# Two small attention tensors allocated ahead of x

**Profile.** One profiled execution on the slowest core, in us unless ns is written; L12 is line 12 of the kernel. 1 busy time (PEld: TensorE's weight loads), 2 busy tenths in 40 slices (PEclk: granted clock), 3 DMA queues, 4 the chain that ended last, 5 costly groups with the idle time before them and its releaser, 6 DMA issues.

```text
span 901.1 us, 15793 instructions
## 1 busy us (share of the span) xinstructions
PE 883.6 (98%) x5565; PEld 866.4 (96%) x5565; DVE 651.0 (72%) x1264; ACT 516.9 (57%) x1051; POOL 17.5 (2%) x81
## 2 busy tenths in 40 slices
PE   7989999999999999999999999999999999999997
PEld 7979999999999999999999999988999999999997
DVE  1687988873787894677995888973787894676773
ACT  3686755553655574555584655663666574656462
POOL 1121000000000000000000000000000000000000
PEclk9998999999999999999999999999999999999999
DMA  9983388787467583345583767889457485336285
GB/s 258 262 219 105 110 299 287 275 273 253 131 201 257 183 282 115 141 140 211 162 271 118 244 235 261 281 307 319 140 197 265 172 290 177 142 140 217 74 245 168
DMA packets 101805, 189.77 MB, mean 211 GB/s; under 512 B 6752, under 2 KB 56928, under 8 KB 101728
## 3 DMA queue, kind: packets, MB, share of 16 engines
q1 hardware_dynamic: 101728, 188.77, 63.8%
HBM read 146.28 MB, written 42.47 MB: 209 GB/s over the span
## 4 chain that ended last, share of the span: by engine, by line
PE 91%; DVE 2%; DMA 2%; ACT 2%; issue 1%; SPq 1%; POOL 0%; ACTq 0%; POOLq 0%; DVEq 0%
PE bank L826 58%; PE bank L911 10%; PE bank L909 9%; PE bank L864 6%; PE bank L867 5%; PE bank L737 1%; DMA columns<-in_g_norm_dram 1%; DMA wo<-wo_dram 1%; PE bank L753 1%; DVE sum_sq L1246 1%; SPq L503 1%; PE bank L767 0%; ACT squares L980 0%; PE bank L724 0%; ACT x_hi L1040 0%
## 5 line engine op out<-in xcount | busy, mean ns | idle before, releaser
L826 PE MATMUL bank<-x_hi,w_hi 128*128 128x384 f32 x1008 | 343.0, 340 | 1.9 <-ACT kv L974 1.7
L826 PE MATMUL bank<-x_lo,w_hi 128*128 128x384 f32 x1008 | 341.7, 339 | 0.0
L826 PE MATMUL bank<-x_hi,w_lo 128*128 128x384 f32 x1008 | 341.4, 339 | 0.0
L826 PEld LDWEIGHTS bank<-x_hi,w_hi 128*128 128x128 f32 x1008 | 190.1, 189 | 5.0 <-issue 2.8
L826 PEld LDWEIGHTS bank<-x_lo,w_hi 128*128 128x128 f32 x1008 | 190.2, 189 | 2.1
L826 PEld LDWEIGHTS bank<-x_hi,w_lo 128*128 128x128 f32 x1008 | 190.1, 189 | 0.0
L1072 ACT ACTIVATE h_parts<-h 128x384 fp32r<-128x384 f32 x184 | 95.7, 523 | 81.9 <-PE bank L911 25.7
L1329 DVE TENSOR_TENSOR w_lo<-s_raw,w_hi 128x512 fp32r<-128x512 f32 x144 | 99.0, 687 | 49.2 <-ACT w_hi L1026 48.4
L1329 DVE TENSOR_TENSOR w_lo<-w_raw,w_hi 128x512 fp32r<-128x512 f32 (+1 forms) x144 | 79.7, 553 | 74.9 <-ACT w_hi L1026 74.9
L1370 DVE TENSOR_TENSOR h_parts<-h,h_parts 128x384 fp32r<-128x384 f32 x184 | 100.1, 553 | 22.2 <-ACT h_parts L1072 21.9
L1161 ACT ACTIVATE bank<-bank 128x384 f32<-128x384 f32 x72 | 34.2, 475 | 106.4 <-PE bank L826 106.4
(11 more groups left out here) (93 smaller groups left out, 857.9 us busy)
## 6 DMA issues: line engine op xcount, KB each, us to landing
wo<-wo_dram SPq DMA_DIRECT2D x60, 512.0 KB, 4.9
s_raw<-s_dram SPq DMA_DIRECT2D x48, 512.0 KB, 4.6
wo<-wo_sums_dram SPq DMA_DIRECT2D x48, 512.0 KB, 4.4
s_dram<-s_raw SPq DMA_DIRECT2D x24, 512.0 KB, 4.8
wo_dram<-wo SPq DMA_DIRECT2D x24, 512.0 KB, 5.1
wo_sums_dram<-h_parts SPq DMA_DIRECT2D x12, 1024.0 KB, 7.0
w_raw<-in_moe_w_a_dram SPq DMA_DIRECT2D x18, 512.0 KB, 3.7
w_raw<-in_moe_w_b_dram SPq DMA_DIRECT2D x18, 512.0 KB, 3.6
```

What stands on the lines that cost most here:

```text
L826: last = pe.matmul(to[:, 0:HT], w[:, u % 2, at, c, :], xx[:, i, c, :], start=(OPENS[i] and c == 0 and n_pass == 0), stop=(c == 1 and n_pas ...
```

**Timings so far.**

- time, median of 3: 901.95 us (900.7 to 902.12)
- profiled execution: 902.7 us, span 901.1 us
- TensorE matmul busy: 883.6 us (98%)
- VectorE busy: 651.0 us (72%)
- ScalarE busy: 516.9 us (57%)
- granted TensorE clock, mean: 0.994
- DMA: 189.77 MB, mean 211 GB/s

**Computes.**

```python
# q, k, v: (4, 8, 576, 64)
kv = np.einsum('bhsd,bhse->bhde', k, v)
out = np.einsum('bhsd,bhde->bhse', q, kv)
rms = np.sqrt(np.mean(out * out, axis=-1, keepdims=True) + 1e-06)
x = (out / rms * g_norm)            # transposed and reshaped to (2304, 512)
x = ((x @ w_a) * (x @ w_b)) @ w_out           # (512, 1536), (512, 1536), (1536, 512)
gate = 1.0 / (1.0 + np.exp(-(x @ w_gate)))
return (gate * (x @ w_val)) @ w_out2          # the second layer's own weights
```

**Patch.** The two tensors `sum_sq` and `half_mean`, each 2 x 8 float32 (64 bytes) in a partition, are allocated ahead of `x` where they were allocated behind `wo_raw`. No instruction is added, removed or reordered.

```diff
+        sum_sq = sb("sum_sq", [ROWS, 2, 2 * GROUP])
+        half_mean = sb("half_mean", [ROWS, 2, 2 * GROUP])
         x = sb("x", [P, KC, TOKENS])
         t_raw = sb("t_raw", [P, 3, 2, HT])
         w_raw = sb("w_raw", [P, 2, KC, 2 * P])
         s_raw = sb("s_raw", [P, 2, 4, 2, P])
         w_hi = sb("w_hi", [P, 2, 7, 2, P], F32R)
         w_lo = sb("w_lo", [P, 2, 7, 2, P], F32R)
         wo_raw = sb("wo_raw", [P, 2, D])
-        sum_sq = sb("sum_sq", [ROWS, 2, 2 * GROUP])
-        half_mean = sb("half_mean", [ROWS, 2, 2 * GROUP])
         rms = sb("rms", [ROWS, 2, 2 * GROUP])
```

**Forecast.** TensorE was taken to bound the kernel, with 91% of the chain of waits and L826 alone 58% of the span. 901.95 - 8.1 gives 893.9 us; predicted 894.0 us, range 890.0 to 903.0.

**Outcome.** The edit hardly moved the run time (-0.43%).

| | before | changed |
|---|---|---|
| time, median of 5 | 901.95 us (900.7 to 903.06) | 897.91 us (896.65 to 899.4) |
| ratio | | 0.9957, interval 0.994 to 0.9973 |
| a second comparison, made later | 901.96 us | 896.92 us, ratio 0.9944, interval 0.9931 to 0.9957 |
| profiled execution | 902.7 us, span 901.1 us | 896.99 us, span 895.4 us |
| TensorE busy | 883.6 us | 879.8 us |

The change makes the kernel 4 to 5 us faster (0.4 to 0.6%). The forecast was 8 us.

The account below looks back on a forecast made before the run.

Parts of the forecast that it names:

- this mechanism: L826's products stream 128 bytes apart from their weights, L909, L864 and L911 0 or 512; distance 0 saves 2.7 ns each.
- the 2.7 ns are no wait: L826 against L909, 176.0 and 173.3 ns: the gap is no wait for other engines, since the 504 stretch is unbroken.
- the rest has slack: VectorE and ScalarE only feed TensorE; their shifted copies have slack and carry nothing of the time.
- The sum, 3,024 x 2.7 ns = 8.1 us: L826 runs 3 x 1,008 = 3,024 times, nearly all on the chain; 2.7 ns saved on each gives 8.1 us.
- The way to slower that was named: At L826 distance 0 collides, projections being fast through pairs 512 apart: another 2.7 ns lost, 910 us; chance of slower 0.09.

**Why the prediction was right in its mechanism and wrong in its size.**

**What the change does.** It makes the input products faster. These are the matmuls of L826, 384 columns each, 504 in each of six tiles, 58% of the span. The byte distance between what they stream and the weights they stream against, within a partition, goes from 128 to 0, and their pitch (the time from one start to the next) falls from 176.0 to 173.7 ns where nothing disturbs it, and the kernel from 901.95 to 897.91 us (in a second comparison from 901.96 to 896.92 us). The forecast had named this mechanism, from the pitches of the kernel before. It is now shown: with everything moved by 128 bytes and the distance kept, the pitch stayed at 176.0 ns (903.99 against 902.59 us); with only the weights' parts moved, the gain came whole (896.75 against 902.59 us); with a distance of 512 it came too (897.35 against 902.59 us). TensorE alone, with no other engine at work, takes 173.3 ns at distance 0 and 176.0 ns at 128. Whether the weights that count are a matmul's own or the next ones, which stand at the same distance in an unbroken stream, is not settled; one alternating pattern of TensorE alone, where only the next weights stood 128 away, and at two of eight places, ran at 174.0 ns a matmul where it has 173.3 with no distance anywhere, which points to the next ones.

**That the 2.7 ns are no wait.** The forecast concluded this from the stretch of 504 being unbroken in the chain. It came out right, but the sign is a weak one: the last tile of the changed kernel is just as unbroken in the chain (87.86 us, x504) and holds a stop of 30 ns in five of its twelve units, at a wait for a sum of VectorE.

**That the rest has slack.** Right for what the move does to VectorE and ScalarE: the gain was whole with x and the raw weights, which they read, left in place. But their slack was not without end: in layer two the faster matmuls used it up, as said below.

**The sum, 3,024 x 2.7 ns = 8.1 us.** This is the step that failed. The price of 2.7 ns is right for an unbroken stream (two streams of TensorE alone give 176.0 - 173.3), but it was charged to all 3,024 input products, with nothing taken off for the places where they alternate with a projection and nothing for waits that come up behind them, and only about two thirds of it came in. The shortfall by place, against 504 x 2.67 ns = 1.35 us a tile:

- The fourth tile (the first of layer two) saved 0.25 us and lost 1.1 us of the forecast. There a direct projection (the output projection of a layer's first tile, 512 columns of `wo` streamed) is worked in between, two matmuls behind every six or eighteen. The change gives the next weights another distance from the `wo` that is being streamed: the way from a projection to an input product rose from 228 to 233 ns, and the input products behind it began with intervals of 180, 176 and 182 ns. A unit, a twelfth of the tile's input products, went from 9.45 to 9.44 us. With the weights' and x's parts both at 0 and wo and h_parts left at 128 the tile took 109.06 us, where it had 109.85 us before and 109.60 us changed. That the places across two matmuls matter is thus shown, for about half of the loss; which of the crossings it is, and where the other half goes, stays open. With TensorE alone the same alternation took 1,514 ns per group of eight matmuls at the places before and 1,519 ns at the changed ones, so it lost 5 ns where 16 were forecast.
- The last two tiles saved 0.75 and 0.78 us and lost 1.2 us together. For 0.7 us of it the cause is shown: faster matmuls arrive at a wait for a sum of VectorE that sits behind the sigmoid of ScalarE, and each such stop costs about 30 ns and some slow matmuls until the rhythm is back. With that sigmoid cut to a few columns they took 87.94 and 87.50 us in place of 88.27 and 87.87; the kernel before, with the same cut, took 902.54 us against 902.71 us, and its tiles did not get shorter. The other 0.5 us is of the kind of the next point.
- The two fast tiles of layer one (the second and third, without a projection in between) lost 0.2 us each: in the third, 87.52 us is 0.16 us over 504 x 173.33 ns, in scattered slow intervals. What makes them is not shown.

That makes 2.7 us; about 5.4 us are left of 8.1. The first tile kept its share nearly whole where it can be measured: its settled unit, input products in alternation with a projection of 384 columns, went from 9.49 to 9.36 us; in its first unit the start and the clock waver by more than what is sought. The medians show 4.0 and 5.0 us, the kernels with the weights' parts alone moved and with a distance of 512 5.8 and 5.2 us, and the intervals of the two comparisons (0.994 to 0.9973, 0.9931 to 0.9957) allow 2.4 to 6.2 us.

**The way to slower that was named** was a collision at distance 0, with the projections saved by their pairs 512 apart. It fell: 0 and 512 cost the same. A smaller form of it was real, and was overlooked: a matmul's weights are loaded while the one before it streams (the profile after has 861.1 us of weight loads beside 879.8 us of matmuls, in a span of 895.4 us), so places that are good inside a matmul may be bad across two.

The Trainium skill says in "TensorE: Matmul & The Clock Gate", section "Step-by-step: what each phase is for", that TensorE has two independent read ports into SBUF and that loading the next weights doesn't steal read bandwidth from the running matmul. No run measured that bandwidth, but the independence is not whole here: with all else idle, the start addresses of the two operands alone, in steps of 32 bytes, move the pitch of 384 columns between 173.3 and 176.7 ns. What inside the chip does that is not shown by any run.

**What to carry to other kernels.**

Where a kernel is bound by back-to-back matmuls on 4-byte operands, read the pitch of each stretch as length over count, and compare stretches of the same shape; a steady difference of a per cent or two may be the byte distance between stationary and streamed operand, and a pad of 64 bytes tries it out. Then count the gain only for unbroken streams: price crossings between two kinds of matmul apart, and look for the next wait that the slower stream was hiding. The best distance depends on the number of columns (0 for 512, 0 or 64 for 384, but 192 for 256 here) and on what stands beside the stream, so it is to be measured per shape and per mixture.

**What the runs showed of the hardware.**

- With TensorE alone and 384 float32r columns, distances of 0, 64 and 224 bytes run at 173.3 ns, 128 at 176.0 ns, and 96 at 176.7 ns; 0, 256 and 512 settle alike.
- With 256 columns 120.0 ns at 0, 117.8 at 64, 118.7 at 128, and 113.3 at 192 for three of four places (117.8 for stationary 64 and streamed 0); with 512 columns 226.7 ns at 0 and 233.3 at 192. The kernel with h_parts at 0 and wo at 192 had its last projection at 113.4 ns a matmul in place of 120.0, and took 893.55 us against 902.12 us; without these two moves, the rest alike, it had taken 895.97 us against 902.71 us.
- With both operands starting 4 bytes past a multiple of 64, 384 columns took 10.80/60 = 180.0 ns, more than at any other pair tried, at a distance of 0.
- Distances across matmuls count as well. TensorE alone took 13.88 us for 80 matmuls of 384 columns in alternation with all operands at 128, and 13.94 us with one pair at 0 and the other at 128, though the distance inside every matmul was 0 in both.
- After a change of distance a stream can take a few slow matmuls (185, 176, 181 ns) before it settles, even where its settled pitch is the lowest; and at distance 192 one pair of addresses ran at 174.7 ns in one run and 176.6 ns in another.
